# Second-layer input sums: GpSimd without pacing, and with the high copies that ScalarE made

### Which function is being tuned?

```python
f = lower_bound + (1 - lower_bound) * sigmoid(f_logit)
h = f[:, t] * h + (1 - f[:, t]) * x[:, t]          # y[:, t] = h, for every token t
# layer 1
h = y @ w_in;   g = maximum(0.01 * h, h);                                   y = g @ w_out
# layer 2
h = y @ w_in2;  g = where(h >= 1, h, where(h <= -1, 0, (h + 1)**2 / 4));    out = g @ w_out2
```

### What does the change do?

GpSimd makes the four sums as soon as the load of V has landed, without waiting for products of the running stage. It then makes the high copies of B22 and T3 itself, ahead of the two low parts. ScalarE no longer makes them. The copies still wait until the last unit of the stage two before is done, since that stage used the same buffers. Stages of layer 1 are made as before.

```diff
@@ gpsimd
             for stage in range(STAGES1, STAGES):
                 before = 4 * (stage - STAGES1)
-
-                def third_product(j):
-                    pool.wait_ge(s_product, len(PRODUCTS) * (PAIRS * (stage - 1) + j - PLAIN) + 6)
-
                 pool.wait_ge(s_loaded, 16 * (stage - STAGES1 + 1))
-                third_product(2)
                 nc.gpsimd.tensor_tensor(block_of(stage, T3), block_of(stage, B22), block_of(stage, B12), ALU.subtract
                                         ).then_inc(s_sums2, 1)
-                third_product(3)
                 nc.gpsimd.tensor_tensor(block_of(stage, T1), block_of(stage, B12), block_of(stage, B11), ALU.subtract
                                         ).then_inc(s_sums2, 1)
-                third_product(4)
                 pool.wait_ge(s_sums2, before + 2)
                 nc.gpsimd.tensor_tensor(block_of(stage, T2), block_of(stage, B22), block_of(stage, T1), ALU.subtract
                                         ).then_inc(s_sums2, 1)
-                third_product(5)
                 pool.wait_ge(s_sums2, before + 3)
                 nc.gpsimd.tensor_tensor(block_of(stage, T4), block_of(stage, B21), block_of(stage, T2), ALU.subtract
                                         ).then_inc(s_sums2, 1)
-                third_product(6)
+
+                pool.wait_ge(s_product, len(PRODUCTS) * (last_unit(stage - 2) - PLAIN + 1))
+                for i, b in enumerate(DOUBLES):
+                    nc.gpsimd.tensor_copy(v_form(stage, HI, b), block_of(stage, b)).then_inc(s_double2_high, 1)
                 for i, b in enumerate(DOUBLES):
                     pool.wait_ge(s_double2_high, 2 * (stage - STAGES1) + i + 1)
                     nc.gpsimd.tensor_tensor(v_form(stage, LO, b), block_of(stage, b), v_form(stage, HI, b).bitcast(f32),
@@ scalar
-            def double2_high(stage, i):
-                b = DOUBLES[i]
-                act.wait_ge(s_sums2, 4 * (stage - STAGES1) + 1)
-                act.wait_ge(s_loaded, 16 * (stage - STAGES1 + 1))
-                act.wait_ge(s_product, len(PRODUCTS) * (last_unit(stage - 2) - PLAIN + 1))
-                nc.scalar.activation(v_form(stage, HI, b), block_of(stage, b), ACT.Copy).then_inc(s_double2_high, 1)
...
-                if j in (4, 5):
-                    (double_high if ahead < STAGES1 else double2_high)(ahead, j - 4)
+                if ahead < STAGES1 and j in (4, 5):
+                    double_high(ahead, j - 4)
...
-                if live and j in (4, 5) and ahead < STAGES:
-                    double2_high(ahead, j - 4)
```

### What does the profiler show before the change?

How to read it: one execution, slowest core, us unless ns; L and a number is a source line. 1 busy time by engine, 2 the same in 40 slices (tenths; PEclk the granted TensorE clock), 3 DMA queues, 4 the chain that set the end, 5 groups by cost and what they waited for, 6 DMA issues and landing times.

```text
span 1041.4 us, 11874 instructions
## 1 busy us (share of the span) xinstructions
PE 1006.0 (97%) x4397; PEld 824.2 (79%) x4397; DVE 782.6 (75%) x823; ACT 685.1 (66%) x971; POOL 170.5 (16%) x179
## 2 busy tenths in 40 slices
PE   8798899999999999999989999999999999999996
PEld 7686688888788888888878878878877887877885
DVE  5446777777867857854578888898888888889885
ACT  6565667767686777766666675667566667567654
POOL 3214232343333410001101100100100010110000
PEclk9899999999999999999999999999999999999999
DMA  6515144144153240044340011110200201100112
GB/s 176 122 39 95 47 116 98 66 121 116 66 157 83 80 108 5 1 172 155 123 157 1 1 41 21 21 40 1 41 7 35 41 0 39 32 10 1 21 21 38
DMA packets 160477, 65.45 MB, mean 63 GB/s; under 512 B 142626, under 2 KB 149924, under 8 KB 160420
## 3 DMA queue, kind: packets, MB, share of 16 engines
q1 hardware_dynamic: 156356, 48.51, 19.5%
q0 software_dynamic: 3584, 15.73, 4.0%
q10 hardware_dynamic: 480, 0.46, 0.2%
HBM read 40.70 MB, written 23.99 MB: 62 GB/s over the span
## 4 chain that ended last, share of the span: by engine, by line
PE 71%; DVE 11%; ACT 9%; issue 4%; SPq 2%; DMA 2%; POOL 0%; DVEq 0%; ACTq 0%
PE S L1058 36%; PE U L1042 33%; ACT G L583 4%; DVE G L856 3%; ACT keep L548 3%; DVE H L831 3%; SPq L271 2%; PE U L1009 2%; DVE H L839 2%; ACT extra L563 2%; DVE VF L813 1%; DVE extra L846 1%; DVE extra L866 1%; DVE V L777 1%; DMA extra<-in_moe_w_out_dram 0%
## 5 line engine op out<-in xcount | busy, mean ns | idle before, releaser
L1058 PE MATMUL S<-G,W_down 128*128 128x512 f32 (+2 forms) x2304 | 571.0, 390 | 12.2 <-DVE G L856 12.2
L1058 PEld LDWEIGHTS S<-G,W_down 128*128 128x128 f32 x2304 | 434.4, 189 | 102.4 <-DVE G L856 14.0
L1042 PE MATMUL U<-VF,W_up 128*128 128x512 f32 (+1 forms) x1848 | 467.1, 392 | 11.5 <-DVE H L839 4.1
L1042 PEld LDWEIGHTS U<-VF,W_up 128*128 128x128 f32 x1848 | 344.6, 188 | 95.2 <-DVE H L839 11.1
L548 ACT ACTIVATE keep<-U 128x512 f32<-128x512 f32 (+1 forms) x352 | 207.7, 590 | 187.7 <-PE U L1042 187.5
L856 DVE TENSOR_TENSOR G<-H,G 128x1024 fp32r<-128x1024 f32 (+3 forms) x208 | 243.7, 1172 | 110.5 <-ACT G L583 109.5
L583 ACT ACTIVATE G<-H 128x1024 fp32r<-128x1024 f32 (+3 forms) x208 | 200.2, 985 | 2.6 <-DVE H L851 0.2
L563 ACT ACTIVATE extra<-extra,half 128x1024 f32<-128x1024 f32 (+1 forms) x96 | 109.3, 1139 | 107.0 <-DVE extra L846 107.0
L851 DVE SCALAR_TENSOR_TENSOR H<-H,extra 128x1024 f32<-128x1024 f32 (+1 forms) x96 | 116.0, 1214 | 40.0 <-ACT extra L563 40.0
L839 DVE TENSOR_TENSOR H<-U,keep 128x1024 f32<-128x1024 f32 (+1 forms) x88 | 107.2, 1218 | 46.5 <-ACT keep L548 45.4
L831 DVE TENSOR_TENSOR H<-U,keep 128x1024 f32<-128x1024 f32 (+1 forms) x88 | 106.7, 1213 | 31.1 <-PE U L1042 21.7
(11 more groups left out here) (75 smaller groups left out, 334.0 us busy)
## 6 DMA issues: line engine op xcount, KB each, us to landing
ready_up<-G POOLq DMA_DIRECT2D x8, 896.0 KB, 3.9
W_up<-ready_up SPq DMA_DIRECT2D x8, 896.0 KB, 5.0
extra<-in_f_logit_dram SPq DMA_DIRECT2D x44, 128.0 KB, 3.3
extra<-in_x_dram SPq DMA_DIRECT2D x44, 128.0 KB, 3.4
middle<-sent SPq DMA_DIRECT2D x22, 256.0 KB, 2.8
V<-middle SPq DMA_DIRECT2D x5, 1024.0 KB, 5.1
out_dram<-extra SPq DMA_DIRECT2D x40, 128.0 KB, 2.7
ready_down<-G POOLq DMA_DIRECT2D x8, 512.0 KB, 2.9
```

The source lines that it names most:

```text
L1042: mm = nc.tensor.matmul(U[:, bank, 0:w], w_form(j, wp, a), v_form(stage, vp, b), start=fresh and i == 0, stop=i == 2, skip_group_check=True)
L1058: mm = nc.tensor.matmul(S[:, 2 * d + h, 0:w], W_down[:, j, wp, at], g_of(u, e, gp)[:, h * w:(h + 1) * w], start=j == 0 and e == 0 and k == ...
```

### What were the times without the change?

| | before |
|---|---|
| time, three runs | 1041.37, 1041.50, 1043.26 us; median 1041.5 us |
| profiled execution | time 1043.26 us, span 1041.4 us |
| busy | TensorE 97%, VectorE 75%, ScalarE 66%, GpSimd 16% |
| granted TensorE clock | 0.989 of full speed |
| stage of 82.0 us (772 to 854 us) | TensorE 81.25, VectorE 71.90, ScalarE 52.48, GpSimd 7.74 us busy |
| high copy on ScalarE (L529) | 12 times, median 634 ns |
| sum on GpSimd (L450, L453, L457, L461) | 6 times each, median 1296 to 1298 ns |
| low part on GpSimd (L466) | 12 times, median 1296 ns, longest 2312 ns |
| GpSimd cast of 128x512 in layer 1 (L435) | 8 times, mean 670 ns |
| low part of G on VectorE (L856) | median 1225 ns, longest 2344 ns |
| load of V from `middle` | 6 issues, 456.4 to 863.2 us, landing after a median of 5.1 us |

### What was predicted before the run?

The prediction took TensorE to bound layer two, with VectorE close behind. Its terms summed to 13.5 + 0.5 - 3.5 - 1.5 = 9.0 us slower, 1050.5 us, range 1041.5 to 1062 us.

### Did it help?

New time over old: 1.0133, so slower.

| | before | after |
|---|---|---|
| runs | 1040.76 to 1043.26 us | 1053.82 to 1056.85 us |
| median | 1041.43 us | 1055.87 us |
| ratio after / before | | 1.0133, 95% interval 1.0113 to 1.0153 |
| profiled execution, time and span | 1043.26 and 1041.4 us | 1056.29 and 1054.2 us |

The account below looks back on a forecast made before the run.

Parts of the forecast that it names:

- ScalarE's relief: Layer two: twelve high copies taken from ScalarE, 7.6 us, were off the path and worth almost nothing.
- VectorE gives way, and TensorE feels it: At stage starts, six GpSimd instructions each push a VectorE instruction back by 0.7 us on average; part reaches TensorE.
- The push for each stage: Unpaced GpSimd work delays VectorE 4.2 us; gaps absorb 1.5 us, 2.7 us reach TensorE in five stages, 13.5 us.
- What comes back: Savings in layer two: 3.5 us from old collisions and some 1.5 us from sums no longer inside later units.
- The old collision: GpSimd subtraction beside a low part of G, making TensorE wait 0.69 us; five times, 3.5 us come back.
- A further 1.5 us, from sums that no longer stand inside later units: Layer two: some 1.5 us saved because the sums leave the later units of a stage.
- The 0.5 us for the load that falls in layer one: The load of layer two's first stage falls in layer one, where VectorE has more room: 0.5 us slower.
- The other side: In the burst GpSimd, not VectorE, yields: collisions cost nothing, 3.5 us come back, 1038 us; chance of faster 0.10.

### Why was the prediction right, and where its sizes were off?

The forecast was 9.0 us slower, to 1050.5 us, and the kernel became 14.4 us slower, 1055.9 us. That lies inside the stated range, but the range (1041.5 to 1062 us) was wide, and its lower end meant no change at all.

The main cause: without pacing, GpSimd's eight instructions for each stage run beside VectorE instructions that work on SBUF alone (the clips of H, the products with the square, the low parts of G), and each of the two engines is held up while the other has the memory. The late VectorE then holds up TensorE, 2.5 us in each of the whole stages 8 to 11. The proof is a pair of kernels with the same work. With these instructions started beside an addition that reads PSUM the changed kernel took 1040.4 us, beside 1042.9 us for the kernel before on the same chip. With one constant changed, so that each started beside an SBUF instruction, it took 1054.6 us, beside 1041.5 us on its chip.

- **ScalarE's relief is worth nothing.** Right. The prediction read it from a copy out of PSUM that idled 1.17 us for its product right after one of the moved copies. With the two copies moved to GpSimd and the pacing kept the time was 1043.6 us beside 1042.9 us, ratio 1.0011 with 1 inside its interval.
- **VectorE gives way, and TensorE feels it.** Right. In the kernel before, a low part of G took 2.34 us beside GpSimd and 1.23 us without it, and TensorE then waited 0.69 us. In the changed kernel a pair of clips took 3.27 us instead of 1.29 us. The rule is the Trainium skill's, on the page "SBUF — State Buffer", section "SBUF: two separate sides": VectorE and GpSimd share one pair of ports under "an exclusive lock", which VectorE wants with two SBUF inputs or in a two-port mode. The traces agree: the additions with one input in PSUM kept 1.2 us and the transposes 0.69 us beside GpSimd, and the clips, the products and the low parts did not.
- **The push for each stage.** The prediction had 4.2 us on VectorE, 1.5 us of it absorbed by gaps and 2.7 us reaching TensorE. Against a kernel with the same order but only 16 columns in each GpSimd instruction, VectorE was (309.55 - 290.76) / 4 = 4.7 us busier in each of stages 8 to 11, and a stage was (346.96 - 334.42) / 4 = 3.1 us longer, so 1.6 us were absorbed. In stage 7, from its first product to that of stage 8, it was 85.27 - 82.74 = 2.5 us. Over five stages that is 15.1 us, where the prediction had 13.5 us.
- **What comes back.** The old collision, of the last GpSimd instruction of a stage with a low part of G, was put at 0.69 us a stage; the kernel before was (336.93 - 334.42) / 4 = 0.63 us a stage longer than the one with 16 columns, and 83.89 - 82.74 = 1.2 us in stage 7, 3.7 us in all, where the prediction had 3.5 us. A further 1.5 us, from sums that no longer stand inside later units, is not in the traces: those 3.7 us are all that comes back. This term had no row behind it, and without it the forecast would have been 10.5 us. The 0.5 us for the load that falls in layer one didn't come either: stage 6 took 81.6 us before and after. In all the change cost 10.0 us in stages 8 to 11 and 1.4 us in stage 7, 11.4 us.
- **The end.** The forecast had no term for TensorE's clock. After the last wait it fell to 1.2 GHz in the profiled execution of the changed kernel and not in that of the kernel before, and the rest of the kernel took 99.2 us instead of 97.7 us from the first product of the last stage on, 1.5 us. The difference up to that product was 11.3 us, and together that is the 12.8 us between the two spans. The medians are 14.4 us apart, 1.6 us more. Most of that is the choice of execution: the profiled one of the kernel before was itself 1.8 us above its median, that of the changed kernel 0.4 us above. How often the clock falls in runs without a profile wasn't measured.
- **The other side.** The way to "not slower" was that GpSimd alone would yield. It yields too: its casts went from 0.61 us, when paced, to a median of 1.60 us. But whichever starts first holds the other: a sum that started 0.01 us behind a low part of G took 2.28 us instead of 1.23 us, and a low part that started 0.11 us behind a sum took 2.26 us. In a chain both lose.

The sums and the copies don't just add up. The sums without pacing alone cost 1.7 us a stage and the copies moved with the pacing kept -0.1 us, but the whole change 2.5 us. In the changed kernel the copies stand beside the products with the square (3.78 us for a pair instead of 2.4 us), and with the pacing kept beside an addition out of PSUM. The two low parts on GpSimd lost their pacing in the change as well and had it in both of those kernels. No run tells what the copies and the low parts cost apart.

### What carries over to other kernels?

In this kernel GpSimd's time beside a nearly full VectorE was priced by its neighbours, not by its length. Where the same holds, put each GpSimd instruction on a semaphore that rises where VectorE starts an instruction with an input in PSUM or a transpose. A wait that looks like needless pacing may be what does this; before it is removed, look in the timeline at what VectorE runs at the moment that it ends. To find such collisions compare one line's shortest and longest duration: 1.2 us and 2.3 us for the same shape was the sign here, and it hides in the busy time, not in the idle time.

### What did the runs show that was not expected?

- One GpSimd instruction in a unit, wrongly placed (at one unit two), cost nearly as much (345.22 us for four stages) as the whole chain at once (346.96 us; 336.93 us before the change).
- Thirty-two GpSimd instructions of full width in four stages, when well placed, cost no more than the same ones with 16 columns, to within 0.04 us.
- After the same wait of 1.85 us ahead of the last 24 down products the granted clock fell to 0.50 in five of eight traces (7.03 to 7.07 us for these products) and stayed at 1.00 in three (5.49 to 5.50 us), 1.5 us of difference at the end of a kernel.
